# Pair stage of a fused attention and expert kernel: slice 1 in pieces, another order of the first features

## The diff under test

Slice 1 of the pair stage, like slice 0, is summed, cast and split in two pieces of 256 columns and the small block, and VectorE's order around it is laid out anew. In slices 1 to 6 TensorE takes the small block (k = 4) last and waits for it on its own. GpSimd starts the first features after the last pair sum, and does the low parts of only the last two blocks of the first chunk; VectorE does the other three, between M's blocks. ScalarE casts the first features in turn with M's blocks.

```diff
--- before.py
+++ after.py
@@ -386,11 +386,15 @@
         def pair_pieces(f):
-            return [(0, 2 * P), (2 * P, 4 * P)] if f == 0 else [(0, 4 * P)]
+            return [(0, 2 * P), (2 * P, 4 * P)] if f < 2 else [(0, 4 * P)]
         def pieces_before(f):
-            return 2 * f + (1 if f > 0 else 0)
+            return 2 * f + min(f, 2)
+        def sums_before(f):
+            return f + min(f, 2)
         def ab_turned_to(f):
@@ -632,7 +636,7 @@
                     pool.wait_ge(ab_ext_ready if f == 0 else ab_rest_ready, 2)
                 if f >= 2:
-                    pool.wait_ge(pair_ready, f)
+                    pool.wait_ge(pair_ready, sums_before(f - 1))
                 a, b = ab_ext[:, 0, f, :], ab_ext[:, 1, f, :]
                 for dst, x, y in pair_terms(pair_v[:, f % 2, :], b, b, a):
                     nc.gpsimd.tensor_tensor(dst, x, y, ALU.mult).then_inc(pair_v_ready, 1)
@@ -650,9 +654,10 @@
                     nc.gpsimd.tensor_tensor(feat[:, k, :], c_sb[:, s, x, :], c_sb[:, s, y, :],
                                             ALU.mult).then_inc(feat_ready, 1)
+            pool.wait_ge(pair_ready, sums_before(FT))
             products(0, 0)
-            features_low(nc.gpsimd, pool, 0, feat_lo_first, (0, 2, 3, 4))
+            features_low(nc.gpsimd, pool, 0, feat_lo_first, (3, 4))
             def step(n, s):
                 if not (isinstance(n, int) and n == CHUNKS - 1):
@@ -964,21 +969,22 @@
             for f in range(FT):
-                pe.wait_ge(pair_hi_ready, 1 if f == 0 else pieces_before(f + 1))
-                pe.wait_ge(pair_lo_ready, 1 if f == 0 else pieces_before(f + 1))
                 if f == 0:
                     pe.wait_ge(w_hi_ready, 8)
                     pe.wait_ge(w_lo_ready, 8)
                 half, ff = divmod(f, 4)
-                for k in range(5) if f == 0 else ORDER:
+                for at, k in enumerate(range(5) if f < FT - 1 else ORDER):
                     bank = k if k < 4 else MISC
+                    pieces = pieces_before(f + 1)
+                    if f < FT - 1 and k < 4:
+                        pieces = pieces_before(f) + (1 if f >= 2 or k < 2 else 2)
+                    if at in (0, 2, 4):
+                        pe.wait_ge(pair_hi_ready, pieces)
+                        pe.wait_ge(pair_lo_ready, pieces)
                     if f == 0 and k >= 3:
                         pe.wait_ge(c_t_ready, k - 2)
-                    if f == 0 and k in (2, 4):
-                        pe.wait_ge(pair_hi_ready, k // 2 + 1)
-                        pe.wait_ge(pair_lo_ready, k // 2 + 1)
                     for n, (a, b) in enumerate(((pair_hi, w_hi), (pair_hi, w_lo), (pair_lo, w_hi))):
                         last = mm(psum[:, bank, :], a[:, f % 2, P * k:P * (k + 1)], b[half][:, ff, :],
                                   start=(f == 0 and n == 0), stop=(f == FT - 1 and n == 2))
@@ -992,10 +998,10 @@
                 first = isinstance(n, int) and n == 0
                 for at, k in enumerate(ORDER):
                     pe.wait_ge(feat_hi_ready, n * 5 + (at + 1))
-                    if first and at != 1:
-                        pe.wait_ge(feat_lo_first, max(at, 1))
+                    if first and at >= 3:
+                        pe.wait_ge(feat_lo_first, at - 2)
                     else:
-                        pe.wait_ge(feat_lo_ready, 1 if first else n * 5 + (at - 3))
+                        pe.wait_ge(feat_lo_ready, at + 1 if first else n * 5 + (at - 1))
                     if first:
                         pe.wait_ge(m_hi_ready, M_HIGHS[at])
@@ -1166,7 +1172,7 @@
                 if f >= 2:
                     act.wait_ge(pair_used, f - 1)
                 for n, (lo, hi) in enumerate(pair_pieces(f)):
-                    act.wait_ge(pair_ready, f + n + (1 if f == 0 else 2))
+                    act.wait_ge(pair_ready, sums_before(f) + n + 1)
                     copy(pair_hi[:, f % 2, lo:hi], pair_sum[:, f % 2, lo:hi]).then_inc(pair_hi_ready, 1)
                     if f == 0 and n == 0:
                         extend_rest()
@@ -1174,9 +1180,8 @@
                      shifted(pair_sum[:, f % 2, :], 4 * P, (0, 4))).then_inc(pair_hi_ready, 1)
                 if f == 0:
                     copy_c(2)
-            features_high(0, range(5))
-            for at, k in enumerate(ORDER):
+            def m_high(at):
+                k = ORDER[at]
                 act.wait_ge(m_ready, at + 1)
                 if k == 4:
                     act.mul(m_rest_hi[:, :], psum[:, MISC, :], 0.5).then_inc(m_hi_ready, 1)
@@ -1186,6 +1191,15 @@
                     act.mul(m_hi[:, k, :], psum[:, k, :], half_rows).then_inc(m_hi_ready, 1)
                 else:
                     copy(m_hi[:, k, :], psum[:, k, :]).then_inc(m_hi_ready, 1)
+            features_high(0, range(3))
+            m_high(0)
+            features_high(0, [3])
+            m_high(1)
+            m_high(2)
+            features_high(0, [4])
+            m_high(3)
+            m_high(4)
             def step(n, s):
                 final = isinstance(n, int) and n == CHUNKS - 1
@@ -1375,7 +1389,7 @@
                 dve.wait_ge(pair_v_ready, 4 * f + products)
                 if f >= 2:
-                    dve.wait_ge(pair_hi_ready, 2 * (f - 1) + 1)
+                    dve.wait_ge(pair_hi_ready, pieces_before(f - 1))
                 tt(pair_sum[:, f % 2, lo:hi], pair_u[:, f % 2, lo:hi], pair_v[:, f % 2, lo:hi],
                    ALU.add).then_inc(pair_ready, 1)
@@ -1403,24 +1417,26 @@
             pair_products(0, range(1, 4))
             pair_lows(0, [0])
             pair_sums(0, 2 * P, NFEAT, 4)
-            pair_lows(0, [1, 2])
-            for f in range(FT):
-                if f == 0:
-                    dve.wait_ge(ab_rest_ready, 2)
+            dve.wait_ge(ab_rest_ready, 2)
+            pair_products(1, [0])
+            pair_lows(0, [1])
+            pair_sums(1, 0, 2 * P, 1)
+            pair_lows(0, [2])
+            pair_products(1, range(1, 4))
+            pair_lows(1, [0])
+            pair_sums(1, 2 * P, NFEAT, 4)
+            for f in range(1, FT):
                 if f < FT - 1:
-                    if f >= 1:
-                        dve.wait_ge(pair_ready, f + 1)
+                    dve.wait_ge(pair_ready, sums_before(f))
                     pair_products(f + 1)
-                if f > 0:
-                    pair_lows(f)
+                pair_lows(f, [1, 2] if f == 1 else None)
                 if f < FT - 1:
-                    if f >= 1:
-                        dve.wait_ge(pair_lo_ready, pieces_before(f))
+                    dve.wait_ge(pair_lo_ready, pieces_before(f))
                     pair_sums(f + 1, 0, NFEAT, 4)
-            features_low(nc.vector, dve, 0, feat_lo_ready, [1])
             for at, k in enumerate(ORDER):
+                if at < 3:
+                    features_low(nc.vector, dve, 0, feat_lo_ready, [at])
                 dve.wait_ge(m_hi_ready, M_HIGHS[at])
                 if k == 4:
```

## The program it belongs to

```python
def _attn_ref(q, k, v):                    # 8 x 8 heads, 576 x 64
    ret = (q @ k.T / sqrt(64)) * Dmat      # decayed, causal
    return ret @ v
def _moe_ref(x, phi, w1, w2):              # x 4608 x 512, 32 slots, 8 experts
    logits = x @ phi
    slot_input = softmax(logits, 0).T @ x
    slot_out[e] = relu(slot_input[e] @ w1[e]) @ w2[e]
    return softmax(logits, 1) @ slot_out
def _moe2_ref(x, w1, w2, w3, w_out):       # w3 1024 x 1024
    return ((x @ w1) * (x @ w2) @ w3) @ w_out
```

## The kernel as it stood

| | before |
|---|---|
| median of 3 runs | 393.46 us |
| profiled execution, its own time | 392.05 us |
| its span in the trace | 390.3 us |
| TensorE matmul busy | 369.6 us, 95% |
| VectorE, ScalarE, GpSimd busy | 159.4, 128.2, 165.2 us |
| share of the chain that ended last, TensorE | 90% |

### Profiler output for the unedited kernel

How to read it: one execution, slowest core, us unless ns; L and a number is a source line. 1 busy time by engine, 2 the same in 40 slices (tenths; PEclk the granted TensorE clock), 3 DMA queues, 4 the chain that set the end, 5 groups by cost and what they waited for, 6 DMA issues and landing times.

```text
span 390.3 us, 10222 instructions
## 1 busy us (share of the span) xinstructions
PE 369.6 (95%) x4215; PEld 276.1 (71%) x4215; DVE 159.4 (41%) x274; ACT 128.2 (33%) x248; POOL 165.2 (42%) x161
## 2 busy tenths in 40 slices
PE   2999999998999999999999999699899999999996
PEld 2887686876777687555656554478788888888885
DVE  1554475455545464350031002778733332233320
ACT  1022313221323144322252222421733454534442
POOL 1563232223222330753555550776745554545530
PEclk9999999999999999999999999989999999999999
DMA  7996999899899978779899970265406655556322
GB/s 247 395 365 230 398 392 391 310 395 389 312 371 336 393 279 338 280 256 417 348 419 422 419 303 2 41 166 155 131 23 223 225 200 186 189 170 234 117 107 107
DMA packets 37884, 104.25 MB, mean 267 GB/s; under 512 B 3988, under 2 KB 6484, under 8 KB 34004
## 3 DMA queue, kind: packets, MB, share of 16 engines
q1 hardware_dynamic: 37844, 103.66, 71.6%
HBM read 93.32 MB, written 10.32 MB: 266 GB/s over the span
## 4 chain that ended last, share of the span: by engine, by line
PE 90%; DVE 3%; issue 2%; DMA 1%; ACT 1%; POOL 1%; SPq 1%; DVEq 0%; ACTq 0%
PE psum L1018 27%; PE psum L827 12%; PE psum L718 10%; PE psum L684 8%; PE psum L842 7%; PE psum L747 5%; PE psum L983 5%; PE psum L704 4%; PE psum L733 4%; PE psum L782 3%; PE psum L758 2%; DMA pkg_sb<-in_tiles 1%; DVE pair_lo L1393 1%; DVE pair_sum L1379 1%; PE psum L952 1%
## 5 line engine op out<-in xcount | busy, mean ns | idle before, releaser
L650 POOL TENSOR_TENSOR feat<-c_sb 128x512 f32<-128x512 f32 x45 | 56.5, 1266 | 47.5 <-PE psum L1018 46.0
L1219 DVE TENSOR_TENSOR weights_t<-psum,const_sb 128x512 f32<-128x512 f32 x72 | 46.3, 684 | 32.0 <-PE psum L684 32.0
L591 POOL TENSOR_TENSOR pkg_sb<-pkg_sb,const_sb 128x512 f32<-128x512 f32 x27 | 28.2, 1043 | 70.1 <-DMA pkg_sb<-in_tiles 70.1
L1018 PE MATMUL psum<-m_hi,feat_hi 128*128 128x512 f32 x144 | 56.0, 389 | 0.0
L1018 PE MATMUL psum<-m_lo,feat_hi 128*128 128x512 f32 x144 | 56.0, 389 | 0.0
L1018 PE MATMUL psum<-m_hi,feat_lo 128*128 128x512 f32 x144 | 56.0, 389 | 0.0
L428 DVE TENSOR_TENSOR feat_lo<-feat,feat_hi 128x512 fp32r<-128x512 f32 x32 | 24.0, 749 | 63.3 <-ACT feat_hi L1163 62.2
L1163 ACT CAST feat_hi<-feat 128x512 fp32r<-128x512 f32 x45 | 27.6, 622 | 38.6 <-POOL feat L650 38.6
L624 POOL TENSOR_TENSOR w_lo<-fold_raw,w_hi 128x512 fp32r<-128x512 f32 x16 | 20.7, 1296 | 44.4 <-ACT wo_hi L1095 44.4
L1037 ACT COPY state_sb<-psum 128x256 f32<-128x256 f32 x32 | 11.9, 373 | 74.2 <-PE psum L733 74.2
L684 PE MATMUL psum<-pkg_sb 64*64 64x128 f32 (+1 forms) x864 | 28.1, 267 | 7.3 <-DMA pkg_sb<-in_tiles 6.9
(11 more groups left out here) (138 smaller groups left out, 572.9 us busy)
## 6 DMA issues: line engine op xcount, KB each, us to landing
pkg_sb<-in_tiles SPq DMA_DIRECT2D x59, 256.0 KB, 6.3
pkg_sb<-in_tiles SPq DMA_DIRECT2D x23, 512.0 KB, 7.1
c_sb<-c_rows SPq DMA_DIRECT2D x45, 256.0 KB
unit_a<-in_units SPq DMA_DIRECT2D x11, 1024.0 KB, 11.0
unit_x<-in_units SPq DMA_DIRECT2D x9, 1024.0 KB, 7.8
out<-out_sb SPq DMA_DIRECT2D x36, 256.0 KB, 2.1
fold_raw<-in_fold SPq DMA_DIRECT2D x12, 512.0 KB, 6.8
unit_a<-in_units SPq DMA_DIRECT2D x12, 512.0 KB, 7.8
```

The costliest lines, as they stand in the source:

```text
L591: nc.gpsimd.tensor_tensor(v_nat(g, t).rearrange("p (h d) -> p h d", h=HEADS), v_nat(g, t).rearrange("p (h d) -> p h d", h=HEADS), decay.un ...
L650: nc.gpsimd.tensor_tensor(feat[:, k, :], c_sb[:, s, x, :], c_sb[:, s, y, :], ALU.mult).then_inc(feat_ready, 1)
L1018: last = mm(psum[:, OUT + b, :], x, y, start=(at == 0 and m == 0), stop=(at == 4 and m == 2))
L1219: tt(weights_t[:, (2 * t + odd) % 4, :].rearrange("p (k b n) -> p k b n", k=2, b=2), psum[:, odd, :].rearrange("p (k b n) -> p k b n", k=2 ...
```

## Forecast, written ahead of the run

TensorE was taken to set the time from the pair stage to the end, except where it waits for VectorE's low parts; 393.46 - 2.7 (earlier slice 2) - 1.0 (wait before slice 7) = 389.8 us, range 388.2 to 392.0.

## Measured

The kernel needs nearly the same time, 0.41% less.

Over 20 runs each, the kernel after took 391.48 us (389.70 to 394.07) and the kernel before 393.56 us (390.06 to 396.03). The ratio is 0.9959, 95% interval 0.9939 to 0.9979: 1.6 us faster, 0.8 to 2.4. The means of the 20 runs, 391.69 and 393.31 us, give the same ratio; the medians lie 2.1 us apart. The forecast was 389.8 us, 3.7 us faster; the measured median lies inside its range, and the gain by the ratio is less than half of what was forecast.

The account below looks back on a forecast made before the run.

Parts of the forecast that it names:

- the term of 2.7 us for the earlier start of slice 2: Pair stage: with slice 1 in two pieces, TensorE starts slice 2 at 256.4 instead of 259.1 us, at full clock.
- VectorE's work up to slice 2 "stays the same but for about 0.2 us": Pair stage: VectorE gains about 0.2 us of starts, loses 0.5 us idle; slice 2's low part ends at about 256.3.
- GpSimd's first features, held back until the last pair sum, leave that sum at 0.72 us, and the wait before the last slice goes: End of pair stage: last sum 0.72 instead of 1.81 us without features beside it; TensorE's 1.0 us wait before slice 7 goes.
- The features come 0.8 us later, and "the casts in PE's order keep the first chunk fed": First chunk: features some 0.8 us later, M stage ending near 277; the other side had late features costing 3 us.
- Everything behind is bound by TensorE, so what is gained arrives at the end: After the pair stage: TensorE sets the time, so both gains, 2.7 and 1.0 us, reach the kernel's end.

## Review

### Why the change gave less than half of the forecast gain

The forecast was 3.7 us: 2.7 us from TensorE starting slice 2 of the pair stage earlier, and 1.0 us from a wait before the last slice. The measured gain is 1.6 us (0.8 to 2.4). **The main cause of the gap, about 1.2 of the missing 2.1 us by an estimate from counts, is that the forecast took the fall of TensorE's clock behind the long wait before slice 1 at its full 1.66 us from one execution, while the executions with such a wait had a fall somewhere in 64% of the cases and those without it still in 34%.** A fall is a time at the lower of TensorE's two clock levels; the stretch compared below runs from the first matmul of the pair stage to the last matmul of the kernel.

- *The step that failed: the term of 2.7 us for the earlier start of slice 2, in which the fall was counted whole.* In the trace of before, nine matmuls behind a 2.09 us wait took 3.71 us, at the lower of the two clock levels (1.2 against 2.4 GHz; a clock of 0.50 was granted from 254 to 256 us), instead of 2.05. In the trace after, that fall is gone, as forecast, and slice 2 starts at the full clock; but another one stands in attention, at 78 to 88 us. Kernels with the long wait (2.1 us) had a fall in 50 of 78 executions, kernels without it in 22 of 64. With the wait alone put back into the changed kernel, a wait of 2.15 us was followed by no fall in the traced execution, whose one fall lay in attention, and 8 of 12 executions had one somewhere. The difference of the shares, 0.64 - 0.34 = 0.30, times 1.66 us is 0.5 us, with the sampling error of the counts alone 0.2 to 0.8 (0.4 if only the runs made together with the experiments are counted without the wait, 18 of 44). The mean granted clock, which also counts executions with more than one fall, gives nearly the same: (1 - granted clock) x span averages 1.35 us with the wait and 0.72 us without it, 0.63 us apart. So 1.0 to 1.2 us of the missing 2.1 go here. The ratios do not show this worth by themselves: with the wait put back the ratio to before was 0.9956 (0.9919 to 0.9993), beside 0.9959 of the whole change.
- *VectorE's work up to slice 2 "stays the same but for about 0.2 us".* It did not: its low part of slice 2 ended 8.67 us after the stage's first matmul, where 8.1 were forecast and 8.28 were measured before. The sum of slice 1 took 0.62 + 0.73 us in pieces instead of 0.98 at once, and a product 0.77 us instead of 0.28; GpSimd was at work beside VectorE in both traces, so the reason is open. TensorE started slice 2 at 8.82 us instead of the forecast 8.2, 0.6 us of the gap. The kernel before with nothing but TensorE's small block last started slice 2 at 8.56 us, with a wait of 1.38 us before slice 1 and no fall in its trace, and took a ratio of 0.9942 (0.9907 to 0.9978): in the trace the pieces of slice 1 brought nothing beyond it.
- *GpSimd's first features, held back until the last pair sum, leave that sum at 0.72 us, and the wait before the last slice goes.* Right in this trace: 0.72 us measured, and slice 6 is followed by slice 7 after 3.41 us instead of 4.67, 1.26 us gained where 1.0 was forecast (the row gives the idle time alone; the restart behind it costs as well). With that hold taken out of the whole change the sum took 1.56 us, TensorE waited 0.6 us, and the stretch grew by 0.74 us. But this term too was read from one execution. With slice 1 in pieces and the first features handled as before, so without the hold, the sum took 0.72 us and slice 7 had no wait: a DMA let the features start only 20.90 us after the stage's first matmul, where they started at 19.9 to 20.6 us in the three traces with the slow sum. How often the kernel before has this wait is not known.
- *The features come 0.8 us later, and "the casts in PE's order keep the first chunk fed".* Half right. The last of the five features ended 1.5 us later against the stage's first matmul (28.66 us after it, 27.15 before). With slice 1 in pieces alone TensorE waited 0.94 us before the first chunk, as ScalarE cast all five features ahead of M's first block; with the new order no trace has that wait. But the low part of the first chunk's third block, now on VectorE, took 1.57 us beside GpSimd and made M's third block late: 0.43 us given back. With that low part on GpSimd the 0.43 us came back, and the ratio was 0.9917 (0.9881 to 0.9952), which is not resolved from the 0.9959 of the whole change.
- *Everything behind is bound by TensorE, so what is gained arrives at the end.* Right: from the third block of the first chunk to the last matmul 102.32 us, against 102.23 before.

The sum over the two traces: 2.04 (slices 0 and 1) + 1.26 (slice 7) - 0.43 (first chunk) - 0.24 (small restarts in slices 2 to 7 and later) = 2.63 us. Without the fall it is 0.97 us, and with 0.5 us as its mean worth 1.5 us, beside 1.6 measured. That the two are so close is in part luck: the measured interval goes from 0.8 to 2.4, and the 1.26 us were read from one execution of each kernel. The median alone would not have told this: the profiled execution of the changed kernel was 2 us longer than the one before, since unchanged code ahead of the stage took 4.66 us more in it.

The Trainium skill, "TensorE: Matmul & The Clock Gate", section "What's actually happening", says that the gate's timing is not tied to the kernel's start and that one kernel meets it differently from run to run. The runs here agree: 35 of 54 executions of the kernel before had a fall and 19 had none, and of three traces of kernels with the long wait those with 2.09 and 2.10 us had the fall behind it and the one with 2.15 us did not. Its section "Wait — 56ns, not 53.3ns?" gives 426.7 ns between matmuls of 512 columns at the lower clock and 215.7 ns at the full one; the trace has 0.43 us at the lower, as stated, and 0.227 us at the full clock, and the measurement decides.

What stays open: whether the fall in attention becomes more or less frequent with anything in the change (the counts do not show where a fall lies, only the eight traces do), how often the kernel before has the wait before the last slice, and how much of the scatter in the ratios of the kernels with a part of the change, 0.9937 to 0.9972, is real; these ratios are not resolved from one another.

### What to carry to other kernels

A fall of the clock behind a wait is to be priced as a chance, not as a row of one trace: look at the granted clock of every execution before and after, and multiply the cost by the difference of the shares. Compare traces by the stretch from the first instruction that the change can move to the last, since the code ahead of it scattered by 4.7 us between two executions here. A wait that hangs on when a DMA lands is a chance in the same way. Before an operation is cut into pieces so that a consumer can start earlier, try to let the consumer take the part last that is ready last: reordering TensorE's waits alone put no instruction on VectorE, which was the limit, and its trace had the stretch at 135.68 us, against 135.84 us with the whole change.

### What the runs showed of the hardware that was not expected

A wait of TensorE of 2.1 us was followed by the lower clock in two traces and not in a third, while waits of 1.3 and 1.4 us were followed by it in none. Each of the falls at full length in the stage slowed eight or nine matmuls of 512 columns, from 0.227 to 0.43 us from start to start. Slice 1 took 5.08 us with a fall (the kernel before) and 3.52 us without one behind an equally long wait (the changed kernel with the wait put back), so a fall cost about 1.56 us there. VectorE's operations often ran far longer beside GpSimd's: the sum of 128 x 544 values took 0.72 us alone and 1.56 to 1.81 us beside the features, the small low part 0.28 us alone and 1.38 us beside them, and a low part of 128 x 512 values 0.69 and 1.57 us. Which of the two started first seems to matter: the sum that started together with GpSimd's features, both at 271.05 us, took 0.72 us, and GpSimd's five features took 7.56 us there against 6.99 us when they ran after it.
